# Transposing q and k on VectorE from 32x32 blocks, for group 12 and later of an attention kernel with two feed-forward layers behind it

**Trace summary.** One profiled execution on the slowest core, in us unless ns is written; L12 is line 12 of the kernel. 1 busy time (PEld: TensorE's weight loads), 2 busy tenths in 40 slices (PEclk: granted clock), 3 DMA queues, 4 the chain that ended last, 5 costly groups with the idle time before them and its releaser, 6 DMA issues.

```text
span 1246.6 us, 18120 instructions
## 1 busy us (share of the span) xinstructions
PE 1218.5 (98%) x6240; PEld 991.6 (80%) x6240; DVE 736.8 (59%) x1434; ACT 559.6 (45%) x1164; POOL 625.1 (50%) x687
## 2 busy tenths in 40 slices
PE   5789999999999999999999999999999999999998
PEld 3667888887888877888888888888888888888887
DVE  6579988888878888788888933223323223223222
ACT  4656767666666666676433322222222222222211
POOL 4468966555666665666543433333334334333332
PEclk9999999999999999999999999999999999999999
DMA  4523434333433333342155441131131221311211
GB/s 122 146 70 102 110 101 137 97 89 92 146 97 104 124 89 104 112 133 84 54 148 177 138 138 52 51 111 51 51 116 46 81 89 49 113 51 51 78 50 60
DMA packets 150949, 118.80 MB, mean 95 GB/s; under 512 B 63680, under 2 KB 115008, under 8 KB 150848
## 3 DMA queue, kind: packets, MB, share of 16 engines
q1 hardware_dynamic: 150848, 117.55, 32.6%
HBM read 96.54 MB, written 20.97 MB: 94 GB/s over the span
## 4 chain that ended last, share of the span: by engine, by line
PE 94%; DVE 2%; ACT 1%; POOL 1%; DMA 1%; issue 1%; SPq 0%; DVEq 0%; ACTq 0%; POOLq 0%
PE psum L557 14%; PE psum L559 14%; PE psum L558 14%; PE psum L576 8%; PE psum L582 7%; PE psum L583 7%; PE psum L581 7%; PE psum L578 7%; PE psum L577 7%; PE psum L651 3%; PE psum L615 3%; PE psum L636 2%; PE psum L593 1%; ACT probs L771 1%; POOL probs L487 0%
## 5 line engine op out<-in xcount | busy, mean ns | idle before, releaser
L472 POOL TENSOR_SCALAR w_out_hi<-w_out_raw 128x512 fp32r<-128x512 f32 x192 | 136.5, 711 | 549.8 <-PE psum L583 312.6
L557 PE MATMUL psum<-x_parts,w_in_hi 128*128 128x512 f32 x768 | 302.9, 394 | 2.6 <-ACT hs L800 2.6
L559 PE MATMUL psum<-x_parts,w_in_lo 128*128 128x512 f32 x768 | 299.4, 390 | 0.0
L558 PE MATMUL psum<-x_parts,w_in_hi 128*128 128x512 f32 x768 | 298.8, 389 | 0.0
L474 POOL TENSOR_TENSOR w_out_lo<-w_out_raw,w_out_hi 128x512 fp32r<-128x512 f32 x192 | 264.2, 1376 | 16.0
L1017 DVE TENSOR_TENSOR g_lo<-act_a,g_hi 128x512 fp32r<-128x512 f32 x192 | 139.9, 729 | 187.1 <-ACT g_hi L812 181.7
L802 ACT ACTIVATE hs<-psum 128x512 f32<-128x512 f32 x96 | 57.4, 598 | 359.9 <-PE psum L559 359.9
L557 PEld LDWEIGHTS psum<-x_parts,w_in_hi 128*128 128x128 f32 x768 | 144.2, 188 | 32.0 <-issue 3.6
L559 PEld LDWEIGHTS psum<-x_parts,w_in_lo 128*128 128x128 f32 x768 | 144.2, 188 | 30.6
L558 PEld LDWEIGHTS psum<-x_parts,w_in_hi 128*128 128x128 f32 x768 | 144.4, 188 | 28.9
L576 PE MATMUL psum<-g_hi,w_out_hi 128*128 128x512 f32 x384 | 157.7, 411 | 0.5 <-issue 0.5
(11 more groups left out here) (76 smaller groups left out, 1657.6 us busy)
## 6 DMA issues: line engine op xcount, KB each, us to landing
w_out_raw<-in_moe_w_out_dram SPq DMA_DIRECT2D x192, 256.0 KB, 2.7
vals<-in_v_dram SPq DMA_DIRECT2D x80, 112.0 KB
w_stage<-in_moe_w_in_dram SPq DMA_DIRECT2D x32, 256.0 KB, 3.0
w_dram<-w_stage SPq DMA_DIRECT2D x16, 512.0 KB, 3.3
raw<-in_k_dram SPq DMA_DIRECT2D x96, 64.0 KB, 2.5
raw<-in_q_dram SPq DMA_DIRECT2D x96, 64.0 KB, 2.3
y_dram<-y_stage SPq DMA_DIRECT2D x24, 256.0 KB, 3.7
x_raw<-y_dram SPq DMA_DIRECT2D x6, 1024.0 KB, 5.1
```

The lines of the kernel that those rows point to most:

```text
L472: pool.tensor_scalar(hi, row, 1.0, 1.0, ALU.mult, ALU.mult).then_inc(w_out_hi_ready, 1)
L557: pe.matmul(to, hi, x[:, 0, c], start=(c == 0), stop=False)
L558: pe.matmul(to, hi, x[:, 1, c], start=False, stop=False)
L559: last = pe.matmul(to, lo, x[:, 0, c], start=False, stop=(c == KC - 1))
```

**Starting point.**

| | before |
|---|---|
| median of 3 runs | 1248.52 us (1247.32 to 1250.91) |
| the profiled execution | 1248.4 us |
| its span, first to last instruction | 1246.6 us |
| mean granted TensorE clock | 0.999 |
| busy TensorE, VectorE, ScalarE, GpSimd | 98%, 59%, 45%, 50% |
| packets of the transfer queue | 150848, 32.6% of 16 engines |

**Computes.**

```python
scores = scale * q @ k.T
rel = pos[:, None] - pos[None, :]
is_global, is_local = pos[None, :] < n_global, (rel >= 0) & (rel < n_local)
keep = is_global | is_local
dist = where(is_global & ~is_local, n_local, abs(rel))
scores = where(keep, scores - slopes[h] * dist, -1e9)
a = softmax(scores)                 # rows of 768 keys, few of them kept
x = (a @ v)                         # to (3072, 512)
h = x @ w1_in;  x = (h * cos(h)) @ w1_out
h = relu(x @ w2_in); out = (h * h) @ w2_out
```

**Change tried.** For groups 12 to 47 (`G > AHEAD`) TensorE no longer turns q and k and ScalarE no longer copies them. SyncE loads each half head (32 of 64 dimensions) of 256 rows by itself into 32 partitions, eight transfers in place of four, so that the blocks of 32x32 lie where VectorE's block transpose (`turn_qk`) needs them. VectorE turns k and q straight into `kq`, in one instruction each, at the head of its pair, and for `r` = 0 copies the first eight keys. `attend` and `scores` wait for other semaphores, and `move_tail` moves ahead of the `w_out` splits by one group. The masks take four VectorE operations in place of ten, with two `affine_select` on GpSimd that write a far distance above the diagonal. Loads of groups 0 to 2, and turning and copying of group 0, move ahead of the branch.

```diff
             def load_qk(G):
-                if G >= 3:
+                if 3 <= G <= AHEAD + 3:
                     sp.wait_ge(qk_transposed, G - 2)
+                if G > AHEAD + 3:
+                    sp.wait_ge(qk_turned, G - AHEAD - 3)
                 for i, src in enumerate((k, q)):
                     for h in range(2):
                         rows = src[b, 2 * j + h, PAD * r:PAD * r + PAD]
+                        if G > AHEAD:
+                            blocks = rows.rearrange("(n p) (a d) -> a p n d", p=32, a=2)
+                            for a in range(2):
+                                at = 64 * h + 32 * a
+                                to = raw[at:at + 32, G % 3, i].rearrange("p t (c d) -> p (t c) d", d=32)
+                                sp.dma_start(to, blocks[a]).then_inc(qk_loaded[G % 3], 16)
+                            continue
...
-            load_qk(0)
+            for G in range(3):
+                load_qk(G)
             def window():
-                load_qk(1)
-                load_qk(2)
...
+            pool.affine_select(out=rel[:, 0:P], in_=rel[:, 0:P], compare_op=ALU.is_ge, fill=FAR, base=0,
+                               pattern=[[-1, P]], channel_multiplier=1).then_inc(iotas_set, 1)
...
             def pair(p, window):          # GpSimd
+                if window and G + 2 < GROUPS:
+                    move_tail(G + 2)
                 if F + 2 < STEPS_ALL:
                     split_out(F + 2)
-                if window and G + 1 < GROUPS:
-                    move_tail(G + 1)
...
             def scores(G):
-                pe.wait_ge(qkT_copied, G + 1)
+                if G <= AHEAD:
+                    pe.wait_ge(qkT_copied, G + 1)
+                else:
+                    pe.wait_ge(qk_turned, G - AHEAD)
...
             def pair(p, window):          # TensorE
                 down(F, window)
-                if window and G + 1 < GROUPS:
-                    transpose_qk(G + 1)
...
+            transpose_qk(0)
             def window():
-                transpose_qk(0)
...
             def pair(p, window):          # ScalarE
-                if window and G + 1 < GROUPS:
-                    copy_qk(G + 1)
...
+            dve.wait_ge(iotas_set, 10)
+            dve.tensor_scalar(keep, rel, nl, None, ALU.is_lt).then_inc(mask_steps, 1)
+            dve.tensor_scalar(dist, rel, nl, None, ALU.min).then_inc(mask_steps, 1)
+            dve.wait_ge(mask_steps, 1)
+            dve.scalar_tensor_tensor(out=keep, in0=col, scalar=ng, in1=keep, op0=ALU.is_lt, op1=ALU.max).then_inc(mask_steps, 1)
+            dve.wait_ge(mask_steps, 3)
+            dve.tensor_scalar(mask, keep, -MASKED / SCALE, MASKED / SCALE, ALU.mult, ALU.add).then_inc(mask_steps, 1)
...
+            def turn_qk(G):
+                b, r, j = place(G)
+                dve.wait_ge(qk_loaded[G % 3], qk_count(G))
+                if r > 0:
+                    dve.wait_ge(tails_moved, tails(G))
+                else:
+                    dve.wait_ge(scores_ready, 2 * (G - PAIRS + 1))
+                keys = dve.transpose(kq[:, j, K_AT:G_B], raw[:, G % 3, 0].rearrange("p t n -> p (t n)"))
+                keys.then_inc(k_turned, 1)
+                last = dve.transpose(kq[:, j, Q_AT:Q_AT + PAD], raw[:, G % 3, 1].rearrange("p t n -> p (t n)"))
+                if r == 0:
+                    dve.wait_ge(k_turned, G - AHEAD)
+                    last = dve.tensor_copy(kq[:, j].rearrange("p (a n) -> p a n", a=2)[:, :, 0:GLOB],
+                                           kq[:, j, None, K_AT:K_AT + GLOB].to_broadcast((P, 2, GLOB)))
+                last.then_inc(qk_turned, 1)
...
             def pair(p, window):          # VectorE
                 if s == 0 and i > 0:
                     copy_out(i - 1)
+                if window and G + 1 < GROUPS:
+                    turn_qk(G + 1)
                 if F + 2 < STEPS:
                     angle(F + 2)
```

More of the change, by code:

```diff
@@ L14 @@
 BIG = 3.0e38
+FAR = 1.0e6
 TWO_PI_HEAD = 6.28125
@@ L125, in build @@
         works = act_a[:].rearrange("p a n -> p (a n)")
-        rel, col, is_local, is_far, mask = (works[:, WB * n:WB * (n + 1)] for n in range(5))
+        rel, col, dist, keep, mask = (works[:, WB * n:WB * (n + 1)] for n in range(5))
         psum = ctx.enter_context(nc.psum_tensor("psum", [P, 8, NT], F32))
-        GEN_BANK, GEN_T_BANK = 7, 6
+        GEN_BANK, T_BANK = 7, 6
         def score_bank(G, h):
@@ L177, in build @@
         qk_transposed = sem("qk_transposed")
+        k_turned = sem("k_turned")
+        qk_turned = sem("qk_turned")
         tails_moved = sem("tails_moved")
@@ L231, in v_count, with qk_count @@
             return 16 * sum(v_dmas(n) for n in range(G % 3, G + 1, 3))
+        def qk_count(G):
+            return 16 * sum(4 if n <= AHEAD else 8 for n in range(G % 3, G + 1, 3))
         def tails(G):
@@ L451, in _ @@
                           allow_small_or_imprecise_dtypes=True).then_inc(iotas_set, 1)
+            pool.wait_ge(iotas_set, 1)
+            pool.affine_select(out=rel[:, 0:P], in_=rel[:, 0:P], compare_op=ALU.is_ge, fill=FAR, base=0,
+                               pattern=[[-1, P]], channel_multiplier=1).then_inc(iotas_set, 1)
+            pool.wait_ge(iotas_set, 3)
+            pool.affine_select(out=rel[:, P + GLOB:P + GLOB + WIN], in_=rel[:, P + GLOB:P + GLOB + WIN], compare_op=ALU.is_ge,
+                               fill=FAR, base=BACK, pattern=[[-1, WIN]], channel_multiplier=1).then_inc(iotas_set, 1)
             def split_w2(n):
@@ L509, in window @@
                         split_in(G)
+                move_tail(AHEAD + 1)
                 normalise(AHEAD - 1)
@@ L586, in transpose_qk @@
             def transpose_qk(G):
-                pe.wait_ge(qk_loaded[G % 3], 64 * (G // 3 + 1))
-                if 0 < G <= AHEAD:
+                pe.wait_ge(qk_loaded[G % 3], qk_count(G))
+                if G > 0:
                     pe.wait_ge(qkT_copied, G)
-                if G > AHEAD:
-                    pe.wait_ge(x_lo_ready, G - 2)
                 for n in range(4):
-                    last = pe.transpose(psum[:, turn_bank(G), P * n:P * n + P], raw[:, G % 3, n // 2, n % 2], ident[:])
+                    last = pe.transpose(psum[:, T_BANK, P * n:P * n + P], raw[:, G % 3, n // 2, n % 2], ident[:])
                 last.then_inc(qk_transposed, 1)
@@ L705, in each @@
                             i, t = divmod(4 * r + n, T)
-                            last = pe.transpose(psum[:, GEN_T_BANK, P * n:P * n + P], gen_raw[:, i, t], ident[:])
+                            last = pe.transpose(psum[:, T_BANK, P * n:P * n + P], gen_raw[:, i, t], ident[:])
                         last.then_inc(gen_transposed, 1)
@@ L758, in copy_qk @@
                 ends = kq[:, j, BACK:Q_AT + 2 * P].rearrange("p (a n) -> p a n", a=2)[:, :, GLOB:]
-                last = act.copy(ends, psum[:, turn_bank(G)].rearrange("p (a n) -> p a n", a=2))
+                last = act.copy(ends, psum[:, T_BANK].rearrange("p (a n) -> p a n", a=2))
                 if r == 0:
                     last = act.copy(kq[:, j].rearrange("p (a n) -> p a n", a=2)[:, :, 0:GLOB],
-                                    psum[:, turn_bank(G), None, 0:GLOB].to_broadcast((P, 2, GLOB)))
+                                    psum[:, T_BANK, None, 0:GLOB].to_broadcast((P, 2, GLOB)))
                 last.then_inc(qkT_copied, 1)
@@ L851, in start_hidden @@
                     round_g(F)
+            copy_qk(0)
             def window():
                 act.wait_ge(consts_set, 2)
-                copy_qk(0)
                 for G in range(AHEAD - 1):
@@ L942, in biases @@
+            dve.wait_ge(mask_steps, 4)
             def biases(j):
                 for h in range(2 * j, 2 * j + 2):
-                    dve.scalar_tensor_tensor(out=bias[:, h], in0=rel, scalar=-SLOPES[h] / SCALE, in1=mask,
+                    dve.scalar_tensor_tensor(out=bias[:, h], in0=dist, scalar=-SLOPES[h] / SCALE, in1=mask,
                                              op0=ALU.mult, op1=ALU.add).then_inc(bias_ready, 1)
+            def turn_qk(G):
[13 more added lines that the diff above has]
+                last.then_inc(qk_turned, 1)
```

28 lines of the change are left out of this document (5 added, 23 removed).

**Outcome.** Change in run time: -1.2%.

The changed kernel takes 1233.26 us (median of 4 runs, 1232.96 to 1235.60), the kernel before, measured beside it, 1247.92 (1247.24 to 1250.91): a ratio of 0.9881 [0.9868, 0.9894]. The forecast was 1231.0, with a range of 1227 to 1239. The profiled execution took 1233.09 us with a span of 1231.2, against 1246.6 before: 15.4 us less where the sum said 17.4. One thing came out otherwise than foretold and costs more than the whole 2.0 us: pairs 1 to 5 did not hide what VectorE took on. Each later pair gave a little more than 0.445 us, which made up for a part of it. Pair 0 ended near its +0.2 us, but by other terms than those foretold.

A forecast was written before the change was run, and what follows sets the result against it. TensorE, without a gap from 91 to 594.8 us, was taken as the bound: 1248.4 - 15.6 (TensorE) + 0.2 (pair 0) - 2.0 (start) = 1231.0 us, with a range of 1227 to 1239.

The forecast's parts named there:

- Pair 0: First pair of the change: transposes ahead of `angle(2)` add 0.84 us, ScalarE's dropped copies save about 0.65, net +0.2 us.
- TensorE's share: 35 sets of transposes leave TensorE's stretch without a gap at 0.445 us each, saving 15.6 us.
- rival (c): TensorE's freed slots are not given back, VectorE or ScalarE already setting the pace; only the start remains, 1246 us; 5%.
- Two transposes at 0.42 us: VectorE's two 128x256 block transposes per pair take 0.42 us each, 0.84 us per pair.
- Rival (b): VectorE bounds all 36 pairs from 1.08 us a transpose on; at 1.66 each the kernel takes 1272 us; 7%.
- The small copy: VectorE's copy of 16 columns, for 12 of the 36 groups, was taken at 0.26 us.
- The cover in late pairs: VectorE needs 12.73 us of TensorE's new 14.05 us period, 1.3 us over, covered by its wait for the sine.
- The early pairs: From 94 to 164.5 us VectorE falls 2.7 us behind, covered by 5.7 us in hand at `low_g(F + 2)`.
- rival (a): VectorE runs out of lead in early pairs if a transpose costs 0.9 us; TensorE stalls, 1233 to 1239 us; 11%.
- The start: Fewer mask operations and group 0's q and k ahead of the branch save 2.0 us, between 1.3 and 3.1.
- The transfers: Eight loads per group cost SyncE 3.9 us, not 2.0, and packets rise to about 187,700; no bound there.

The follow-up runs named there:

- turn_from_18: The changed kernel, but TensorE and ScalarE still turn groups 12 to 17 and VectorE turns only from group 18 on: 1232.78 us, ratio 0.9878 to before.
- turn_twice: The changed kernel with two more block transposes per group on VectorE, written into a spare tile: 1235.17 us, ratio 0.9898 to before.
- turn_late: The changed kernel with VectorE's `turn_qk(G + 1)` moved from the head of the pair to behind `invert(G)`: 1233.06 us, ratio 0.9877 to before.
- start_only: The kernel before with only the new masks and group 0's turning, copy and the loads of groups 0 to 2 ahead of the branch: 1246.51 us, ratio 0.9979.
- small_pieces: The kernel before with q and k of groups 12 and later loaded as eight transfers of 128 B pieces, not four of 256 B: 1250.36 us, ratio 1.0011.
- copies_act: The changed kernel with the second copy of `probsT` moved from VectorE to ScalarE for the first six pairs: 1231.25 us, ratio 0.9870 to before.
- copies_late: As copies_act, with VectorE's `turn_qk(G + 1)` also moved behind `invert(G)`: 1232.86 us, ratio 0.9878 to before.
- late_mid: The changed kernel with `turn_qk(G + 1)` behind `invert(G)` on VectorE and `front(F + 4)` between ScalarE's two sines: 1232.34 us, ratio 0.9877 to before.
- front_mid: The changed kernel with ScalarE's copy of the hidden block, `front(F + 4)`, moved between the two sines of a pair: 1232.61 us, ratio 0.9872 to before.
- copies_late_mid: As copies_late, with `front(F + 4)` also moved between ScalarE's two sines: 1228.81 us, ratio 0.9841 to before.

**Why the prediction was right, and where it was off.**

**TensorE's share: right where TensorE has no gap, and a little small.** The late period is 14.04 us, and behind 165 us there is no gap. The 30 late sets gave 14.1 us in the changed kernel and 14.2 in turn_from_18, 0.47 each, where 0.445 was read from the pitches around one set. That is 0.8 us more than foretold, and it hid a part of what the early pairs lost. The other five of the 35 sets lie in the early pairs and gave nothing. So rival (c), that the freed slots are not given back, is out for the late pairs and true of the early ones.

**Two transposes at 0.42 us: right.** All 36 of the first kind and of the second (by form; then the spread of the first, ns min/median/max):

```profile
L962 DVE STREAM_TRANSPOSE kq<-raw 128x256 f32<-128x256 f32 x36 | 15.5, 431 | 0.0
L964 DVE STREAM_TRANSPOSE kq<-raw 128x256 f32<-128x256 f32 x36 | 14.3, 397 | 0.0
```

```profile
L962 DVE STREAM_TRANSPOSE kq<-raw x36: 427/431/435, 77.9 to 562.5; 128x256 f32<-128x256 f32 x36
```

That is 0.83 us per pair against 0.84. Rival (b) needed 1.08 each. The estimate from the Trainium skill ("VectorE: DVE Perf Modes", section "The three transpose paths"), 0.62 us by elements from its figure for bf16, is too high by half for this shape. The small copy was taken at 0.26 and took 0.37 on average; 12 of them took 4.4 us, 1.3 more than taken.

**The cover in late pairs: right in kind.** VectorE's waits for ScalarE in one late pair after (timeline of VectorE):

```profile
210.83 0.17 DVE L992 TENSOR_SCALAR row_sum<-row_sum 128x4 f32<-128x4 f32 x1 [0.65 <-ACT probs L790]
212.87 1.31 DVE L1033 TENSOR_TENSOR act_a<-hs,act_a 128x512 f32<-128x512 f32 x2 [1.66 <-ACT act_a L825]
```

For the sine it waits 1.66 us (2.04 before, about 1.3 foretold). Over 165 to 580 us these waits are 32.8 us in 24 places after and 56.9 in 29 before; some late pairs have none now. With the transposes doubled (turn_twice) none is left in that stretch, and TensorE still keeps its pace.

**The early pairs: the step that failed.** The prediction held the debt of 2.7 us "covered", with "5.7 us in hand", and named `low_g(F + 2)` as what is late next. TensorE has no wait on `g_lo` in the early pairs, so that edge did hold; another, shorter one did not. VectorE's lateness reaches TensorE by way of the second sine, behind which ScalarE holds the copy that frees TensorE's next bank. From `scores(12)` to `scores(17)` are 70.5 us before and 71.2 after, where five sets fewer should have made it 68.2: 3.0 us lost. Of these 2.03 us are the waits for `hs`; the rest lies in the pitch of the matmuls beside them (a matmul just behind a wait takes 0.47 us, one in the stream comes every 0.23).

That is rival (a)'s result with its price for a transpose at 0.42 and not at 0.9; in pairs 1 to 5 VectorE had no lead to run out of. The prediction noted that it is what stands behind VectorE that counts, but followed only one consumer of it.

The size of the debt, 2.7 us foretold and 3.0 lost, agrees in part by luck, since it takes VectorE's other work as fixed. Between 95 and 165 us the second operation of `angle` took, after and then before (count, busy us, mean ns):

```profile
L1023 DVE TENSOR_SCALAR turns<-turns 128x512 f32<-128x512 f32 x10 | 11.2, 1121 | 0.3
```

```profile
L999 DVE TENSOR_SCALAR turns<-turns 128x512 f32<-128x512 f32 x10 | 7.1, 706 | 0.3
```

Unstretched it takes 0.43 us. The means of all four operations of `angle` add up to 4.15 us a step after and 3.74 before, against 2.24 unstretched (0.43, 0.43, 0.69, 0.69): as much more per pair, 0.8 us, as the two transposes themselves. Against it, the small `row_sum` operation fell from 0.68 to 0.16 us. GpSimd, busy 58 to 64 us of these 70, is the likely cause of the stretching; no run took its work away.

**Pair 0: the size right, the terms not.** Taken at +0.2 us, measured at +0.3 up to `scores(12)`. The wait for `row_min` rose from 1.38 to 2.72 us, as the transposes stand ahead of `angle(2)`; the 1.88 us for `hs` behind it went. But from 85.6 to 88.6 us seven matmuls ran at a pitch of 0.43 in place of 0.23, some 1.4 us more, and the set of transposes itself, some 0.4 us, was gone. The prediction had the first at 0.2 us net and the other three not at all; that they nearly cancel is luck. turn_late took the longer stall and the low clock away and had `scores(12)` 1.0 us earlier than the changed kernel; pairs 1 to 5 took that back, and the body stayed.

**The total.** 30 late sets gave 14.1 us, the first six took 1.0: 13.1, where 15.4 was foretold. The measured 1233.26 us lies in the forecast's range, and just as well at the lower end of rival (a)'s 1233 to 1239.

**The start: right, as far as the runs can tell.** 2.4 us between the medians of start_only and before (1.2 to 4.1 by the interval), 2.3 between the two profiles, 2.0 taken. The rows on VectorE and GpSimd after:

```profile
8.72 0.99 DVE L952 SCALAR_TENSOR_TENSOR bias<-act_a 128x368 f32<-128x368 f32 x2 [1.03 <-issue]
...
16.32 2.24 POOL L505 TENSOR_SCALAR probs<-probs,row_inv 128x128 f32<-128x128 f32 x4 [1.36 <-DVE row_inv L994]
```

The bias comes at 8.72, 3.5 us earlier than in the earlier trace rows, and `normalise(0)` at 16.32, 2.7 earlier. Of these 2.7 us 0.4 are lost by 71 us in this execution. TensorE now comes to some loads before they land, which may be where; this is not shown. From its waits:

```profile
PE psum L610 <- DMA raw<-in_q_dram: 10.6, 5, 5.8
```

Of this, 5.8 us lie before the first transpose and 4.8 in four later ones.

**The transfers: right.** The queue went from 150848 to 190016 packets, 187,700 foretold. That is 64 per group more than foretold, 16 for each of the four further transfers; small_pieces, with the same number of transfers, has the same 190016. Behind 91 us no engine's wait on them appears.

**What stays open.** Why copies_act and copies_late gave almost nothing and the three edits together 3.7 us is argued, not shown. The argument: with `front(F + 4)` behind the second sine, time freed on VectorE still ends in TensorE's wait for `hs`; with the copies on VectorE, moving `front` only passes the wait on to `probsT` (3.3 us in late_mid); only with both edges gone can VectorE's freed time reach TensorE. front_mid's edit with the copies but without turn_late wasn't run. What the stretching of VectorE's elementwise work beside GpSimd costs the early pairs was not separated either: a kernel with GpSimd's `split_in` out of the way wasn't tried. So that pairs 1 to 5 give nothing back is shown; that VectorE's full list alone is the reason is not.

**What to carry to other kernels.**

When work moves to an engine that is nearly full in one stage, list everyone who waits for it there and take the shortest edge, those through a third engine's queue too; the slack of one consumer says nothing of the others. In a stretch where such an engine is full, moving one wait, or curing a clock drop, can give nothing (four orders here, bodies within 0.7 us), because another edge takes its place; compare the whole stretch and not one wait. Move the work only from the stage on where the engine has idle time, or, as copies_late_mid did here, take load off the early stage and its next edges away together.

**What the runs showed of the hardware.**

The f32 block transposes of 128x256 never stretched beside GpSimd: 427 to 435 ns from first to last. Elementwise operations of 512 columns do, with one input and with two. The source views of the changed kernel over the whole span (ns min/median/max):

```profile
L1023 DVE TENSOR_SCALAR turns<-turns x96: 426/428/1405, 64.8 to 696.7; 128x512 f32<-128x512 f32 x96
```

```profile
L1027 DVE SCALAR_TENSOR_TENSOR act_a<-turns,act_a x96: 691/692/1675, 66.3 to 697.9; 128x512 f32<-128x512 f32 x96
```

The Trainium skill ("SBUF — State Buffer", section "SBUF: two separate sides") says that VectorE and GpSimd exclude each other only where a VectorE operation reads two SBUF inputs or runs in a mode with two ports; by that rule the trace agrees if the block transpose runs in no such mode, and these rows show nothing against it; no run here shows which mode it is.

TensorE's clock fell to the 1.2 GHz level (0.89 of full speed as the mean of 80 to 95 us) behind the stall of pair 0 in the six kernels where it lasted 2.72 to 3.06 us, and stayed at 1.00 where it lasted 1.38 to 1.85 us. turn_late is without the fall and has the same body, so here the fall cost nothing that can be told from the body.
